# Attention on one core: tile 3's scores in the attended values' banks, and another order of VectorE's work

**Profile.** How to read it: one execution, slowest core, us unless ns; L and a number is a source line. 1 busy time by engine, 2 the same in 40 slices (tenths; PEclk the granted TensorE clock), 3 DMA queues, 4 the chain that set the end, 5 groups by cost and what they waited for, 6 DMA issues and landing times. The chain is left out here.

```text
span 1074.3 us, 19204 instructions
## 1 busy us (share of the span) xinstructions
PE 1069.1 (100%) x6687; PEld 965.3 (90%) x6687; DVE 710.1 (66%) x1497; ACT 425.3 (40%) x984; POOL 361.3 (34%) x493
## 2 busy tenths in 40 slices
PE   9999999999999999999999999999999999999999
PEld 7778989989898998989899898989989899898997
DVE  7789876656465665646566564756656687586682
ACT  6998536234161423415142341514334434132220
POOL 3786604223040322304032240403214285154420
PEclk9999999999999999999999999999999999999999
DMA  8772211212111121111112111111211002102002
GB/s 190 193 172 71 60 40 40 61 40 59 40 39 39 39 59 39 59 39 39 40 38 59 39 59 39 39 40 38 59 43 57 24 23 74 40 21 77 22 1 88
DMA packets 93429, 60.04 MB, mean 56 GB/s; under 512 B 32928, under 2 KB 79776, under 8 KB 93376
## 3 DMA queue, kind: packets, MB, share of 16 engines
q1 hardware_dynamic: 92144, 59.02, 19.8%
q10 hardware_dynamic: 1232, 0.33, 0.2%
HBM read 56.94 MB, written 2.40 MB: 55 GB/s over the span
## 5 line engine op out<-in xcount | busy, mean ns | idle before, releaser
L782 POOL TENSOR_TENSOR hl<-kept_c,hh 128x320 fp32r<-128x320 f32 (+1 forms) x128 | 104.9, 820 | 525.0 <-ACT kept_c L983 525.0
L2042 PE MATMUL bank<-w2h,hh 128*128 128x512 f32 x680 | 266.2, 392 | 0.0
L2044 PE MATMUL bank<-w2h,hl 128*128 128x512 f32 x680 | 264.8, 389 | 0.0
L2043 PE MATMUL bank<-w2l,hh 128*128 128x512 f32 x680 | 264.8, 389 | 0.0
L1535 DVE SCALAR_TENSOR_TENSOR acc<-bank,P,acc 128x512 f32<-128x512 f32 x135 | 101.4, 751 | 196.0 <-PE bank L2044 196.0
L1894 PE MATMUL bank<-xh,w1h 128*128 128x320 f32 (+1 forms) x704 | 210.0, 298 | 0.7 <-DVE kept_c L1364 0.7
L1364 DVE TENSOR_TENSOR kept_c<-bank,kept_c 128x256 f32<-128x256 f32 (+1 forms) x440 | 184.1, 454 | 39.0 <-PE bank L1896 35.0
L1896 PE MATMUL bank<-xh,w1l 128*128 128x320 f32 (+1 forms) x704 | 208.3, 296 | 0.0
L1895 PE MATMUL bank<-xl,w1h 128*128 128x320 f32 (+1 forms) x704 | 208.3, 296 | 0.0
L981 ACT ACTIVATE hh<-kept_c 128x256 fp32r<-128x256 f32 (+1 forms) x256 | 113.2, 443 | 156.6 <-DVE kept_c L1364 156.6
L881 ACT ACTIVATE kept_one<-bank 128x256 f32<-128x256 f32 (+1 forms) x88 | 34.8, 395 | 322.6 <-PE bank L1896 322.5
(11 more groups left out here) (162 smaller groups left out, 1434.3 us busy)
## 6 DMA issues: line engine op xcount, KB each, us to landing
raw<-in_moe_w SPq DMA_DIRECT2D x32, 512.0 KB, 3.6
raw<-in_moe_w SPq DMA_DIRECT2D x32, 256.0 KB, 2.8
raw<-in_moe_w SPq DMA_DIRECT2D x64, 128.0 KB, 2.7
bias<-cum_dram SPq DMA_DIRECT2D x14, 256.0 KB, 3.8
raw<-in_moe_w_a SPq DMA_DIRECT2D x12, 256.0 KB, 2.9
raw<-in_moe_w_b SPq DMA_DIRECT2D x24, 128.0 KB, 3.0
raw<-in_moe_w_out SPq DMA_DIRECT2D x6, 512.0 KB, 3.7
bias_tail<-cum_dram SPq DMA_DIRECT2D x16, 144.0 KB, 4.3
```

Source lines behind the costliest of these rows:

```text
L782: pool.tensor_tensor(hl[:, 3 - place, columns(b, s)], src[:, 0:width(s)], hh[:, place, columns(b, s)].bitcast(F32), ALU.subtract).then_inc ...
L2042: pe.matmul(bank, hh[:, place, at], w2h[:, place, :], start=(nth == 0), stop=False)
L2043: pe.matmul(bank, hh[:, place, at], w2l[:, place, :], start=False, stop=False)
L2044: ins = pe.matmul(bank, hl[:, 3 - place, at], w2h[:, place, :], start=False, stop=(nth == 3))
```

**Old kernel.**

- time, median of 3 (lowest to highest): 1075.88 us (1075.62 to 1077.22)
- span of the profiled execution: 1074.3 us
- PE busy (matmuls): 1069.1 us, 100%
- PEld busy (weight loads): 965.3 us, 90%
- DVE busy (VectorE): 710.1 us, 66%
- ACT busy (ScalarE): 425.3 us, 40%
- POOL busy (GpSimd): 361.3 us, 34%
- DVE's first scaling of a pass: 26.07, 36.97, 47.87 and 58.77 us

**Computes.**

```python
# q, k, v: (2, 8, 576, 64); s: (2, 8, 576)
scores = (1 / np.sqrt(D)) * np.matmul(q, k.transpose(0, 1, 3, 2))
cum = np.cumsum(np.maximum(s, 0.0), axis=-1)
bias = -(cum[:, :, :, None] - cum[:, :, None, :])
scores = np.where(causal, -1e9, scores + np.minimum(bias, 0.0))
scores = scores - np.max(scores, axis=-1, keepdims=True)
attn = np.exp(scores)
attn = attn / (np.sum(attn, axis=-1, keepdims=True) + 1e-09)
attn_out = np.matmul(attn, v)
# then: x = attn_out as (1152, 512); P = Sinkhorn(softmax(x @ w_gate))
#       out = sum over e of P[:, e] * (relu(x @ w1[e]) @ w2[e]);  result = ((out @ w_a) * (out @ w_b)) @ w_out
```

**Modification.** Tile 3's scores go to X_BANK and no longer to S_BANK[0:2], and TensorE makes them right behind tile 2's, ahead of the transposes; they wait for both scalings of the pair two before. The transposed q and k go to S_BANK[1] and S_BANK[0] and wait for tile 1's biases. The attended values wait for tile 3's biases. On VectorE, both scalings come first, the last bias of tile 1 comes before the copy of unit 5, the second of tile 2 before the copy of unit 4, and those of tile 3 before and behind the copy of unit 3, with the low parts of q and k behind them.

```diff
--- before.py
+++ after.py
@@ -205,6 +205,7 @@
     zero_rows, at = sb("zero_rows", [HEADS, S], F32, at)
     banks = [nc.alloc_psum_tensor(f"bank{i}", [PART, 512], F32) for i in range(8)]
     S_BANK, R_BANK, X_BANK = banks[0:4], banks[4:6], banks[6:8]
+    QK_BANK = [S_BANK[1], S_BANK[0]]
     FIRST_BIAS = [S_BANK[2], R_BANK[1]]
     L1_BANK, L2_BANK = banks[0:4], banks[5:8]
 
@@ -886,7 +887,7 @@
             z = p % 2
             act.wait_ge(tr_mm, 3 * p + i + 1)
             if i < 2:
-                copy(qk[z][:, 0, i, 0:MAIN], X_BANK[i][:, :], tr_hi)
+                copy(qk[z][:, 0, i, 0:MAIN], QK_BANK[i][:, :], tr_hi)
             else:
                 copy(qk[z][:, 0, :, MAIN:S],
                      ring_bank("tail", p)[:, 0:2 * TAIL].rearrange("p (i s) -> p i s", i=2), tr_hi)
@@ -1248,7 +1249,7 @@
             z = p % 2
             dve.wait_ge(tr_hi, 3 * p + i + 1)
             if i < 2:
-                dve.tensor_tensor(qk[z][:, 1, i, 0:MAIN], X_BANK[i][:, :], qk[z][:, 0, i, 0:MAIN].bitcast(F32),
+                dve.tensor_tensor(qk[z][:, 1, i, 0:MAIN], QK_BANK[i][:, :], qk[z][:, 0, i, 0:MAIN].bitcast(F32),
                                   ALU.subtract).then_inc(tr_lo, 1)
             else:
                 dve.tensor_tensor(qk[z][:, 1, :, MAIN:S],
@@ -1261,7 +1262,7 @@
             z = p % 2
             c = column(t, r)
             n = PART * (t + 1)
-            bank = S_BANK[2 + r if t == 2 else r]
+            bank = X_BANK[r] if t == 3 else S_BANK[2 + r if t == 2 else r]
             col = PART if t == 1 else 0
             if (t, r) in ((0, 1), (2, 0), (3, 1)):
                 dve.wait_ge(sc_mm, 5 * p + max(t, 1))
@@ -1423,28 +1424,28 @@
 
         for k in range(-1, PAIRS):
             scale_x(k - 2, 0)
+            scale_x(k - 2, 1)
             low_qk(k, 2)
-            scale_x(k - 2, 1)
             if k == PAIRS - 1:
                 copy_pT(k - 1, 5)
             biased(k, 0, 1)
             biased(k, 0, 0)
             biased(k, 1, 1)
+            biased(k, 1, 0)
             if k < PAIRS - 1:
                 copy_pT(k - 1, 5)
-            biased(k, 1, 0)
             add_eps(k - 1)
             biased(k, 2, 0)
+            biased(k, 2, 1)
             copy_pT(k - 1, 4)
-            biased(k, 2, 1)
             invert(k - 1)
+            biased(k, 3, 1)
             copy_pT(k - 1, 3)
+            biased(k, 3, 0)
             low_qk(k + 1, 0)
             low_qk(k + 1, 1)
             if k == -1:
                 tail_constants()
-            biased(k, 3, 1)
-            biased(k, 3, 0)
             biased_tail(k, 0)
             biased_tail(k, 1)
             if k == PAIRS - 1:
@@ -1717,11 +1718,11 @@
                 return
             z = p % 2
             if i < 2:
-                bank = X_BANK[i]
+                bank = QK_BANK[i]
 
                 pe.wait_ge((q_loaded, k_loaded)[i][z], DMA * (3 * (p // 2 + 1) - (1 if z == 0 else 0)))
-                at_least(pe, tr_lo, 3 * (p - 1) + i + 1)
-                at_least(pe, x_scaled, 2 * (p - 3) + i + 1)
+                if p > 0:
+                    pe.wait_ge(sc_done, 10 * (p - 1) + BIASED_NTH[1, 1 - i])
                 for t in range(FULL):
                     ins = pe.transpose(bank[:, t * PART:(t + 1) * PART],
                                        nat[z][:, i, t, :, :].rearrange("p r d -> p (r d)"), ident[:, :])
@@ -1757,17 +1758,17 @@
 
 
 
-        SCORE_TILES = [(0, [(0, 0), (1, PART)]), (2, [(2, 0)]), (0, [(3, 0)])]
+        SCORE_TILES = [(S_BANK[0:2], [(0, 0), (1, PART)]), (S_BANK[2:4], [(2, 0)]), (X_BANK, [(3, 0)])]
 
         def score_products(p, g):
             z = p % 2
-            first, tiles = SCORE_TILES[g]
+            own, tiles = SCORE_TILES[g]
             for nth, (t, col) in enumerate(tiles):
                 n = PART * (t + 1)
                 for i, (a, b) in enumerate(TERMS):
                     for r in range(2):
                         rows = slice(r * D, (r + 1) * D)
-                        ins = pe.matmul(S_BANK[first + r][:, col:col + n], qk[z][rows, a, 0, t * PART:(t + 1) * PART],
+                        ins = pe.matmul(own[r][:, col:col + n], qk[z][rows, a, 0, t * PART:(t + 1) * PART],
                                         qk[z][rows, b, 1, 0:n], start=(nth == 0 and i == 0),
                                         stop=(p >= MASKED_FROM and nth == len(tiles) - 1 and i == 2))
             if p >= MASKED_FROM:
@@ -1776,10 +1777,10 @@
         def score_masks(p, g):
             if not 0 <= p < MASKED_FROM:
                 return
-            first, tiles = SCORE_TILES[g]
+            own, tiles = SCORE_TILES[g]
             for nth, (t, col) in enumerate(tiles):
                 for r in range(2):
-                    ins = pe.matmul(S_BANK[first + r][:, col + t * PART:col + (t + 1) * PART], identb[:, :], maskb[:, :],
+                    ins = pe.matmul(own[r][:, col + t * PART:col + (t + 1) * PART], identb[:, :], maskb[:, :],
                                     start=False, stop=(nth == len(tiles) - 1))
             ins.then_inc(sc_mm, 1)
 
@@ -1788,7 +1789,6 @@
                 return
             if g == 0:
                 pe.wait_ge(tr_lo, 3 * p + 2)
-                at_least(pe, sc_done, 10 * (p - 1) + 8)
                 if p == 0:
                     pe.wait_ge(const_set, 3)
                 score_products(p, 0)
@@ -1798,7 +1798,7 @@
                     pe.wait_ge(first_bias, 1)
                 score_products(p, 1)
             else:
-                pe.wait_ge(sc_done, 10 * p + 4)
+                at_least(pe, x_scaled, 2 * (p - 1))
                 score_products(p, 2)
 
         def score_tail(p, half):
@@ -1869,8 +1869,8 @@
                 last = max((by[u] for u in units if u in by), default=0)
                 if last:
                     pe.wait_ge(done, len(by) * p + last)
-            if p + 2 < PAIRS:
-                pe.wait_ge(tr_lo, 3 * (p + 2) + g + 1)
+            if p + 1 < PAIRS:
+                pe.wait_ge(sc_done, 10 * (p + 1) + BIASED_NTH[3, g])
             at_least(pe, x_scaled, 2 * (p - 1) + g + 1)
             tiles = [j for j in range(QT) if j * PART < hi]
             for j in tiles:
@@ -1898,7 +1898,7 @@
 
         def keep_going():
 
-            pe.matmul(S_BANK[0][:, 0:PART], own_half[:, :], own_half[:, :], start=True, stop=True)
+            pe.matmul(X_BANK[0][:, 0:PART], own_half[:, :], own_half[:, :], start=True, stop=True)
 
         pe.wait_ge(half_set, 4)
         for i in range(WARM_UP):
@@ -1938,6 +1938,8 @@
                 transpose_p(k - 1, 2)
             score(k, 1)
             score_masks(k, 1)
+            score(k, 2)
+            score_masks(k, 2)
             if k < PAIRS - 1:
                 transpose_p(k - 1, 5)
                 if k != 1:
@@ -1955,9 +1957,7 @@
                 spread_first_bias(0)
                 for i in range(2):
                     keep_going()
-            score(k, 2)
             transpose_p(k - 1, 3)
-            score_masks(k, 2)
             transpose_p(k - 1, 6)
             score_tail(k, 0)
             transpose_p(k - 1, 0)
```

**Forecast.** The prediction took a TensorE–VectorE chain of transposes and copies without room to bound each pass: 7 x 0.75 = 5.3 us lost, less perhaps 0.4 for the first pair, giving 1080.8 us, range 1078.0 to 1082.5.

**Effect.** The kernel needs nearly the same time, 0.36% more.

The changed kernel took 1080.14 us (median of 5, 1079.93 to 1080.88) against 1075.88 us before: 1.0036 of its time, 95% interval 1.0025 to 1.0048. It is slower by 4.26 us. The profiled execution spans 1079.1 us, 4.8 us more than the one before.

The account below looks back on a forecast made before the run.

Parts of the forecast that it names:

- No room in the chain: TensorE/VectorE chain of transposes and copies: unit 3's copy ends at 54.36, unit 0 starts at 54.42, so delaying it delays the pass.
- Unit 5 and unit 4 late by 0.6 us: Tile 3's 0.89 us of scores ahead of unit 5 on TensorE delay units 5, 7, 1 and 4 by 0.6 us.
- The bias in place of a shorter one, 0.13 us: On VectorE between unit 4's and unit 3's copies, tile 3's bias of 0.68 us replaces tile 2's of 0.55: 0.13 later.
- Two waits, not one: TensorE's time no longer spent on scores behind unit 4 becomes waits for the copies of units 4 and 3.
- Seven passes times 0.75 us, 5.3: Passes 1 to 7, which copy units, each lose 0.75 us, 5.3 us in all.
- The first pair wins 0.4 us: At the start, the first pair's scores are ready sooner, which perhaps takes 0.4 us off the loss.
- Nothing absorbed behind the attention: The experts start when the attention ends, TensorE being busy throughout, so little of the delay is absorbed.
- The strongest way to the other side: Earlier scores remove VectorE's 0.86 us idle stretch, copies not late: some 0.4 us saved in seven passes, 1073 us; faster: 0.07.

**Why the prediction was right.**

The forecast was 1080.8 us, slower, within 1078.0 to 1082.5; the kernel took 1080.14 us. In what follows a unit is one of the eight groups of exponentials that TensorE transposes in a pass, in the order 5, 2, 7, 1, 4, 3, 6, 0, into two banks in turn; VectorE copies 5, 4 and 3 out, and a bank is free for the next unit but one when its copy is done. The main cause of the loss is in the steady passes: 11.50 us each instead of 10.90, because tile 3's scores, moved ahead of the transposed exponentials, let unit 4 be copied 0.69 us later, and because tile 3's bias stands ahead of unit 3's copy. With the scores put back behind unit 4 and the copy ahead of the bias, the passes took 10.89 us again and the kernel 1076.59 us.

- **No room in the chain.** The prediction read that unit 0's transpose began 0.06 us behind unit 3's copy, and concluded that any delay of the copy is one of the pass. This held: the copy ended 0.59 us later, unit 0 started 0.59 us later, the pass was 0.60 us longer. The same rule holds in two more kernels. Counted from the pass's first scaling, the copy ended at 6.49 us before, at 6.61 with the scores put back behind unit 4, at 7.08 in the changed kernel and at 7.43 with the scores just ahead of unit 4, and the passes, of 10.90, 11.02, 11.50 and 11.85 us, are each 4.41 or 4.42 us more. TensorE's matmuls had no wait in a steady pass before, so moving its work had no idle stretch of theirs to fill (its weight loads had gaps of up to 0.36 us).
- **Unit 5 and unit 4 late by 0.6 us.** Measured: 0.69 us for both copies. That unit 4 is what matters was shown by the kernel with the scores just ahead of unit 4. Unit 5 was as early as before there, unit 4's copy a further 0.34 us late, and the pass 11.85 us. The 0.6 us was an estimate for 0.89 us of moved work, and near the mark.
- **The bias in place of a shorter one, 0.13 us.** Wrong in sign and small. From the start of unit 4's copy to the end of unit 3's there were 1.93 us before and 1.83 after. The old copy of unit 3 had itself waited for its transposes (0.29 us from the start of the reciprocal to it), and the bias filled that gap, starting 0.12 us behind the reciprocal. The prediction had 0.6 + 0.13, rounded to 0.75 us, for a pass; it measured 0.69 - 0.10, 0.60.
- **Two waits, not one.** The prediction saw waits for the copies of units 4 and 3. Both are there, and they are two paths, where its sum followed one. With unit 3's copy put ahead of the bias alone, that copy ended at 6.46 us, as early as before, and the pass still took 11.18 us: 0.32 of the 0.60 us came back, and the rest is the wait of 0.42 us of unit 6 for unit 4's copy, which makes unit 6 begin 0.27 us later than before.
- **Seven passes times 0.75 us, 5.3.** Passes 1 to 7 lost 3.8 us: six times 0.60, and 0.20 in pass 5 (pass 1 is read from the kernel with the first pair's two edits undone, where 0.60 us stayed ahead of pass 2). The latter had been 11.30 us in the kernel before, since TensorE waited there for a load of k; in the slower pass that wait is gone. The prediction took all passes as equal. With a load of 512 KB of the experts' weights moved behind those of q and k in the kernel before, the pass took 10.89 us.
- **The first pair wins 0.4 us.** This step failed. It lost 0.82 us instead: the prediction counted what earlier scores give and not what stands behind them in the lists. The scores put ahead of the transposes of the second pair's q and k made ScalarE copy these 1.1 us later, counted from the first bias, and the first pair's exponentials stand behind those copies in its list, so that TensorE waited 0.81 us for one of them. Beside it, VectorE made the low parts of q and k behind the biases. Undoing either for the first pair left the kernel at 1080.26 and 1080.9 us; undoing both gave 1079.47 us, and the time from the first bias to the first scaling of pass 2 fell by 0.82 us.
- **Nothing absorbed behind the attention.** Nearly right: 0.34 us came back behind pass 7, where 10.47 us became 10.13. It goes with the same two moves, as the stretch took 10.45 us with both undone; by what path was not tested.
- **The strongest way to the other side,** that the earlier scores take VectorE's idle stretch ahead of unit 4's copy away, at 1073 us, did not happen. VectorE still idled 0.72 us there and 0.60 more ahead of unit 5's copy: in both places it waited for TensorE's transposes.

Too large a sum for the passes and the wrong sign at the start partly cancelled: 5.3 us against 3.8, and -0.4 against +0.8. That the time came out within 0.7 us of the forecast is in that part luck; the direction and the path through unit 3's copy are not.

What the parts are worth depends on what stands beside them. The kernel with only the banks changed, and both lists as before, took 1079.74 us, since the attended values waited 0.55 us a pass for tile 3's bias in their new banks; the one with only VectorE's order changed took 1080.92 us, since they waited 0.54 us for the low parts of q and k in the old ones. The banks and the rest of the order fit each other and cost a steady pass nothing. TensorE's scores ahead of the transposes, and the bias ahead of the copy, are what was slower: alone they cost 0.29 and 0.13 us a pass, together 0.61. The waits are all written in the kernel, bank by bank. The Trainium skill, PSUM — Partial Sum Buffer, section "PSUM bank collisions raise a hardware error", says that the hardware does not stall an engine for a bank in use, so that a kernel must guard them itself; no run here shows a collision.

**What to carry to other kernels.**

Where one engine has no gap in a steady pass, as here, do not expect moving its work earlier to gain anything by itself: look at which item is then pushed back, and at who frees the bank of the item behind that one. In this ring of two banks, the copies that free them belonged ahead of other work of the copying engine, even where the latter was ready (0.13 to 0.32 us a pass). When two moves are suspected, measure all four combinations, for their costs need not add up. Read the first and the last passes apart from the steady ones: in-order lists can hold two waits side by side there, of which undoing one shows nothing.

**What the runs showed of the hardware.**

The clock granted to TensorE fell in one profile. In the changed kernel with one edit, the low parts of the second pair's q and k made ahead of the first pair's tile 3 biases, TensorE stood for 0.81 us and then 0.53 us between 15 and 17.8 us, and by stages of 1 us the profile has (us, then busy time of TensorE's matmuls, weight loads, VectorE, ScalarE and GpSimd, then the granted clock, the share of DMA and GB/s):

```profile
17.00:18.00 1.00, 0.47 (x7) 0.27 (x6) 0.56 (x4) 1.00 (x5) 0.46 (x2) 0.88 0.54 187
18.00:19.00 1.00, 1.00 (x8) 1.00 (x10) 0.83 (x6) 1.00 (x4) 0.46 (x1) 0.50 0.13 47
19.00:20.00 1.00, 1.00 (x8) 0.55 (x4) 0.57 (x4) 0.87 (x3) 1.00 (x3) 0.50 0.70 221
20.00:21.00 1.00, 1.00 (x6) 0.70 (x5) 0.00 (x0) 0.00 (x0) 0.32 (x2) 0.50 0.66 223
```

The granted clock was 0.50, that is 1.2 instead of 2.4 GHz, for some three microseconds; in the stage behind these it was 0.91. In them, twelve matmuls, of 384 and 512 columns, took 2.61 us at a place where they took 1.49 with the clock at 1.00, in the kernel that has that edit and the first pair's tile 3 scores put back too:

```profile
17.77 2.61 PE L1775 MATMUL bank<-qk 64*128 64x384 f32 x12 [0.53 <-DVE neg_max L1295]
```

```profile
16.14 1.49 PE L1775 MATMUL bank<-qk 64*128 64x384 f32 x12 [0.21 <-DVE neg_max L1295]
```

That execution took 1082.72 us, and the four others of the same kernel 1080.25 to 1080.93. Waits of the same lengths at the same place, in the kernel with VectorE's list of before, left the clock at 1.00. The Trainium skill, TensorE: Matmul & The Clock Gate, Part 1, gives the same two levels, with which these rows agree, and has the clock fall after an idle stretch. Here TensorE had two short waits with about 1.4 us of work between them, so that rule alone does not account for the fall; why it came in one of two such profiles stays open.

The second thing is a late load. In pass 5 TensorE's matmuls waited 0.2 us for k in the kernel before (pass of 11.30 us), and in the changed kernel, 0.6 us a pass slower, not at all. With both moves undone they waited 1.4 us for q, with the scores alone put back 1.3 us, at passes of 10.89 and 11.02 us. With the weights' load moved behind q and k there was no such wait, in either kernel that had it moved. That slower passes hide the load fits the first two numbers. Why the wait was 0.2 us in one profile and 1.3 to 1.4 in two others, whose executions were 1.2 to 1.4 us above their medians, is not shown.
